# Order of TensorE's work in a recurrence tick, and where the attention's split queries and keys are copied

## What was changed

- TensorE's tick is reordered: `RU` (reads) goes up behind `RV`; `TR` (turn) goes from the head of the tick to behind the first turned states; `corrections` goes behind `turn_solved`. The list of banks, ScalarE's and VectorE's orders follow; on VectorE `rvmat` comes before the second `advanced` and `rumat` before the third.
- A wait of TensorE for a count that it has already waited for is left out (`until`), in both halves.
- Lead: units 11 to 15 are prepared at tick -3 rather than -10; ScalarE masks before it drains; loads of the fourth keys, values, `vtok` and the unit matrices are issued up front, the last from a separate 32x32 array.
- Attention: the high keys are written by ScalarE to one row half per head, and copied to the other by GpSimd (by ScalarE for the first batch); low keys are only written in rows 0 to 63, with zeros in rows 64 to 127, written once. VectorE starts on each head as soon as its high part is there. The `qk` products come before the mixer's pieces in their step, and three of them in earlier steps.

```diff
-        fills += [(x, n) for x, n in [("TR", a), ("UT", y), ("LV", m), ("L", a)] + [("N", f) for f in small_units(k)] +
-                  [("RV", a), ("TA", m), ("RU", y), ("ST", s), ("U", s), ("WT", m), ("Y", y)] if live(n)]
+        fills += [(x, n) for x, n in [("UT", y), ("LV", m), ("L", a)] + [("N", f) for f in small_units(k)] +
+                  [("RV", a), ("RU", y), ("TA", m), ("TR", a), ("ST", s), ("WT", m), ("U", s), ("Y", y)] if live(n)]
...
-    late = {-LEAD + 10: (11, 16), 0: (16, 19), 1: (19, 22), 2: (22, 25), 3: (25, 28)}
+    late = {-3: (11, 16), 0: (16, 19), 1: (19, 22), 2: (22, 25), 3: (25, 28)}
...
+            reached = {}
+            def until(signal, count):
+                if reached.get(signal.name, 0) < count:
+                    reached[signal.name] = count
+                    pe.wait_ge(signal, count)
...
             for k in ticks:                          # TensorE
-                if live(a):
-                    turn(a)
                 if live(y):
                     turn_corrections(y)
...
                 if live(a):
                     scores(a, "RV")
+                if live(y):
+                    reads(y)
                 if live(s):
                     advance(s, 1)
                 if live(m_):
                     solve(m_)
                 if live(s):
                     advance(s, 2)
-                if live(y):
-                    reads(y)
+                    turn_states(s, False)
+                if live(a):
+                    turn(a)
                 if live(s):
-                    turn_states(s, False)
                     advance(s, 3)
                     turn_states(s, True)
-                    corrections(s)
                 if live(m_):
                     turn_solved(m_)
+                if live(s):
+                    corrections(s)
                 if live(m_):
                     moves(m_)
...
-                if live(s):                          # VectorE
-                    advanced(s, 1)
                 if live(a):
                     masked(rvmat[:, a % RING, 0:HEADS[g], :], ("RV", a), HEADS[g])
+                if live(s):
+                    advanced(s, 1)
+                if live(y):
+                    masked(rumat[:, y % 2, 0:HEADS[g], :], ("RU", y), HEADS[g])
                 if live(s):
                     advanced(s, 2)
                     advanced(s, 3)
                 if live(n):
                     prep_prefix(n)
-                if live(y):
-                    masked(rumat[:, y % 2, 0:HEADS[g], :], ("RU", y), HEADS[g])
...
-        at = {2: ("q", 0, 0), 3: ("k", 0, 0), ATT - 1: ("q", 0, 1), ATT + 1: ("k", 0, 1),
+        at = {1: ("q", 0, 0), 2: ("k", 0, 0), 3: ("k", 0, 1), ATT - 1: ("q", 0, 1),
               ATT + 6: ("q", 1, 0), ATT + 10: ("k", 1, 0), ATT + 12: ("q", 1, 1), ATT + 14: ("k", 1, 1)}
...
+        def own_half(x, el):
+            return 0 if x == "q" else el
...
+            for s in dup_pos:                        # GpSimd, high keys of batches 1 to 3
+                for el in range(2):
+                    pool.wait_ge(qk_hi, 2 * qk_pos[s] + el + 1)
+                    m = nc.gpsimd.tensor_copy(kh[(1 - el) * HD:(2 - el) * HD, el, hs], f(kh[el * HD:(el + 1) * HD, el, hs]))
+                m.then_inc(doubled, 1)
...
                 for el in range(2):                  # ScalarE
-                    for top in range(1 if x == "q" else 2):
-                        m = cp(dst[top * HD:(top + 1) * HD, el, :], o[el * HD:(el + 1) * HD, 0:HALF], ACT.Copy)
-                m.then_inc(free_a, 1)
+                    to = own_half(x, el)
+                    m = cp(dst[to * HD:(to + 1) * HD, el, :], o[el * HD:(el + 1) * HD, 0:HALF], ACT.Copy)
+                    if x == "k" and a == 0:
+                        m = cp(dst[(1 - to) * HD:(2 - to) * HD, el, :], o[el * HD:(el + 1) * HD, 0:HALF], ACT.Copy)
+                    m.then_inc(qk_hi, 1)
+                act.wait_ge(qk_hi, 2 * qk_pos["qk", a, x, pair, h] + 2)
+                act.sem_inc(free_a, 1)
...
+                        cp(kl[HD:P, :, :], ident[HD:P, 0:1].unsqueeze(2).to_broadcast([P - HD, 2, S]), ACT.Copy, scale=0.0).then_inc(cast, 1)
...
                 for el in range(2):                  # VectorE
-                    for to in ((1,) if x == "q" else (0, 1)):
-                        fr = 0 if x == "q" else to
-                        m = v.tensor_tensor(lo[to * HD:(to + 1) * HD, el, hs], o[el * HD:(el + 1) * HD, 0:HALF],
-                                            f(hi[fr * HD:(fr + 1) * HD, el, hs]), ALU.subtract)
+                    fr = own_half(x, el)
+                    dve.wait_ge(qk_hi, 2 * qk_pos["qk", a, x, pair, h] + el + 1)
+                    m = v.tensor_tensor(lo[to * HD:(to + 1) * HD, el, hs], o[el * HD:(el + 1) * HD, 0:HALF],
+                                        f(hi[fr * HD:(fr + 1) * HD, el, hs]), ALU.subtract)
```

More of the change, by code:

```diff
@@ L273, in store_inverses @@
                 load_tinv(u, 0)
+            load_unit_matrices()
+            load_rmask(0)
+            load_values(0)
+            load_vtok(0)
+            load_keys(3)
+            load_rmask(1)
+            load_values(1)
+            load_values(2)
+            load_decay(3)
             for k in ticks:
                 y = k - 3
-                if k == -LEAD + 8:
-                    load_unit_matrices()
                 if k == INV0:
                     store_inverses(0)
-                if live(k + 2):
+                if k >= 0 and live(k + 2):
                     load_rmask(k + 2)
                 q, i = divmod(k + LEAD + 5, PER)
-                if i == 0 and PW <= q < NG:
+                if i == 0 and PW + 1 <= q < NG:
                     load_decay(q)
                 q, i = divmod(k + LEAD + 4, PER)
-                if i == 0 and 3 <= q < NG:
+                if i == 0 and 4 <= q < NG:
                     load_keys(q)
@@ L370, in _ @@
                         pool.wait_ge(full, pos["L", a - PF] + 1)
+                    else:
+                        pool.wait_ge(hm_in, 16)
                     spread(amask[0:RW[g], a % PF, 0:HEADS[g], :], pack1[0:RW[g], a // PER % P1, a % PER, AVEC, :], g).then_inc(am_ready, 1)
@@ L398, in bank @@
                     if prev in a_pos:
-                        pe.wait_ge(free_a, a_pos[prev] + 1)
+                        until(free_a, a_pos[prev] + 1)
                     else:
-                        pe.wait_ge(free_v, v_pos[prev] + 1)
+                        until(free_v, v_pos[prev] + 1)
                 return rot[i % RING]
             def from_v(step):
-                pe.wait_ge(free_v, v_pos[step] + 1)
+                until(free_v, v_pos[step] + 1)
             def from_a(step):
-                pe.wait_ge(free_a, a_pos[step] + 1)
+                until(free_a, a_pos[step] + 1)
             def cols(t, rows, n, w):
@@ L417, in small @@
                 o = bank(("N", f))
-                pe.wait_ge(amn_ready, f + 1)
+                until(amn_ready, f + 1)
                 for c in range(CPB):
@@ L428, in turn @@
                 o = cols(bank(("TR", a)), P, 4, R)
-                pe.wait_ge(scaled, a + 1)
+                until(scaled, a + 1)
                 for x in (KEY, BVEC, AVEC):
@@ L571, in _ @@
                 if k == 0:
-                    pe.wait_ge(consts_in, 3 * 16)
+                    until(consts_in, 3 * 16)
                 if k == 2:
-                    pe.wait_ge(zeroed, 2)
-                if live(a):
-                    turn(a)
+                    until(zeroed, 2)
                 if live(y):
@@ L619, in zero, with mask_small @@
                 cp(t, hm[:, 0:1].to_broadcast(list(t.shape)), ACT.Copy, scale=0.0).then_inc(zeroed, 1)
+            def mask_small(f):
+                u, g = unit(f)
+                R, nh = RW[g], HEADS[g]
+                act.wait_ge(scaled, f + 1)
+                if f >= PF:
+                    act.wait_ge(full, pos["N", f - PF] + 1)
+                for j in range(nh):
+                    last = cp(amaskn[0:R, f % PF, j, :], pack1[0:R, f // PER % P1, f % PER, AVEC, :], ACT.Copy, scale=hm[0:R, j:j + 1])
+                last.then_inc(amn_ready, 1)
+            zero(carry[:, :, :].rearrange("p x e -> p (x e)"))
             for k in range(-LEAD - 1, NUNIT + 3):
                 a, m_, s, y = k, k - 1, k - 2, k - 3
[L623 to L629, removed]
                 if live(y):
@@ L637, in _ @@
                     cp(alv[:, m_ % 2, 0:nh, D:2 * D], own_heads(got(("LV", m_)), nh), ACT.Copy).then_inc(free_a, 1)
+                if k < -1:
+                    for f in small_units(k + 1):
+                        mask_small(f)
                 for f in small_units(k):
@@ L652, in _ @@
                         .then_inc(free_a, 1)
+                if live(a):
+                    u, g = unit(a)
+                    R, nh = RW[g], HEADS[g]
+                    o = got(("TR", a))
```

(41 more changed lines are left out.)

50 lines of the change are left out of this document (20 added, 30 removed).

## The computation

```python
for t in range(S):                                   # recurrence, for every (b, h)
    y[t] = r[t] @ state
    Sa = state @ a[t]
    state = state * w[t][:, None] - outer(Sa, b[t]) + outer(v[t], k[t])
# mixture of attention experts, x = y as (B, S, 320)
for e in range(4):
    q, k, v = x @ wq[e], x @ wk[e], x @ wv[e]
    out += gate[e] * (softmax_causal(q @ k.T / 8) @ v @ wo[e])     # gate: softmax of the top 2 of x @ w_gate
# mixers
h = relu(x.T @ w_tok1) @ w_tok2;   u = x + h.T
y = u + relu(u @ w_ch1) @ w_ch2
```

## The kernel as it stood

| | us |
|---|---|
| median of three executions | 1299.51 |
| their range | 1299.27 to 1306.89 |
| profiled execution, its own time | 1309.0 |
| span of the profile | 1307.2 |
| TensorE busy (share of the span) | 1157.9 (89%) |
| VectorE busy | 656.2 (50%) |
| ScalarE busy | 482.1 (37%) |
| GpSimd busy | 328.6 (25%) |
| mean granted TensorE clock | 0.95 of full speed |

### Its profile

The page is one execution under the profiler, slowest core; times in us unless marked ns, Lnnn a source line. Parts: engine busy times, 40 slices in busy tenths (PEclk is TensorE's granted clock), DMA queues, the critical chain, the costliest instruction groups (busy, mean ns, idle before and its releaser), DMA issues.

```text
span 1307.2 us, 30682 instructions
## 1 busy us (share of the span) xinstructions
PE 1157.9 (89%) x11950; PEld 1003.6 (77%) x11950; DVE 656.2 (50%) x1788; ACT 482.1 (37%) x1403; POOL 328.6 (25%) x552
## 2 busy tenths in 40 slices
PE   2179999999999999997768988999889998899998
PEld 0157888888888888877556877888878887789898
DVE  7675666666665455443663344533445424444211
ACT  4343444444444233324442333433344333433211
POOL 4247748449485471000620000000000000000000
PEclk9968999999999999996789989999899998999999
DMA  7563373463633413132211000010000010000000
GB/s 152 139 140 92 82 165 100 112 155 96 148 109 80 111 46 87 49 87 75 65 70 37 1 1 11 11 44 4 1 11 11 2 47 1 11 1 11 11 11 21
DMA packets 124928, 78.72 MB, mean 60 GB/s; under 512 B 92684, under 2 KB 117252, under 8 KB 124788
## 3 DMA queue, kind: packets, MB, share of 16 engines
q1 hardware_dynamic: 124788, 76.76, 23.0%
HBM read 62.58 MB, written 14.16 MB: 59 GB/s over the span
## 4 chain that ended last, share of the span: by engine, by line
PE 42%; DVE 6%; ACT 5%; issue 2%; DMA 0%; SPq 0%; ACTq 0%; DVEq 0%
PE bank L1025 21%; PE ybank L1025 10%; PE bank L1170 3%; ACT qks L1307 2%; DVE qks L1427 2%; PE bank L1155 2%; PE sbank L1144 2%; PE sbank L1145 1%; DVE mx L1462 1%; PE ybank L1246 1%; ACT probs L1320 1%; DVE h L1481 1%; ACT h L1327 1%; DVE on L1475 1%; PE bank L1183 0%
## 5 line engine op out<-in xcount | busy, mean ns | idle before, releaser
L1025 PE MATMUL bank<-us,wc 128*128 128x256 f32 x1152 | 163.1, 297 | 1.3 <-DVE h L1481 1.3
L1025 PEld LDWEIGHTS bank<-us,wc 128*128 128x128 f32 x1152 | 153.8, 203 | 3.6 <-DVE h L1481 2.0
L1025 PE MATMUL ybank<-wc,h 128*128 128x320 f32 x864 | 149.3, 321 | 0.0
L1481 DVE SCALAR_TENSOR_TENSOR h<-bank,h 128x512 fp32r<-128x512 f32 x72 | 49.8, 691 | 189.4 <-ACT h L1327 189.4
L1025 PEld LDWEIGHTS ybank<-wc,h 128*128 128x128 f32 x864 | 132.9, 195 | 0.2
L1320 ACT ACTIVATE probs<-sbank,nm 128x128 f32<-128x128 f32 (+5 forms) x84 | 53.3, 634 | 163.2 <-DVE nm L1463 163.2
L729 DVE SCALAR_TENSOR_TENSOR stt<-cbank,total,bd 120x120 f32<-120x120 f32 (+1 forms) x198 | 67.1, 339 | 60.6 <-PE cbank L506 50.5
L1427 DVE TENSOR_TENSOR qks<-bank,qks 64x384 fp32r<-64x384 f32 x96 | 53.3, 555 | 73.4 <-ACT qks L1307 72.6
L384 POOL TENSOR_TENSOR invs<-invs,outer 128x31 f32<-128x31 f32 (+15 forms) x155 | 86.4, 557 | 12.1
L1327 ACT ACTIVATE h<-bank 128x512 fp32r<-128x512 f32 x72 | 43.0, 597 | 119.0 <-PE bank L1025 116.7
L379 POOL TENSOR_TENSOR outer<-mats,invs 128x31 f32<-128x31 f32 (+15 forms) x155 | 81.2, 524 | 21.9 <-DMA invs<-in_ident 12.5
(11 more groups left out here) (152 smaller groups left out, 2633.0 us busy)
## 6 DMA issues: line engine op xcount, KB each, us to landing
pack<-in_em SPq DMA_DIRECT2D x17, 720.0 KB, 6.5
rmask<-in_rz SPq DMA_DIRECT2D x60, 180.0 KB, 2.6
pack<-in_em SPq DMA_DIRECT2D x60, 120.0 KB, 2.3
decay<-in_wz SPq DMA_DIRECT2D x17, 255.0 KB, 3.4
vtok<-in_vn SPq DMA_DIRECT2D x6, 640.0 KB, 5.0
probs<-x_scratch SPq DMA_DIRECT2D x4, 960.0 KB, 5.3
out<-yst SPq DMA_DIRECT2D x24, 160.0 KB, 1.9
x_scratch<-ystage SPq DMA_DIRECT2D x60, 60.0 KB, 1.6
```

The source lines that it names most:

```text
L1025: m = nc.tensor.matmul(o, l, rr, start=first and n == 0, stop=last and n == len(pairs) - 1)
L1481: v.scalar_tensor_tensor(h2[:, i % 3, 1, :, :], o, 0.0, f(h2[:, i % 3, 0, :, :]), ALU.max, ALU.subtract)\
```

## Forecast, written ahead of the run

The prediction took TensorE to bound the kernel in the ticks and summed 1299.5 - 30 (ticks) - 13 (attention) - 4 (lead) + 2 (zeros) = 1254.5 us. It predicted 1254 us, 1230 to 1279 in 8 cases of 10.

## Timing with the edit

New time over old: 0.9579, so faster.

| | before | after |
|---|---|---|
| median, us | 1303.05 (1299.27 to 1306.89) | 1247.63 (1246.48 to 1250.86) |
| ratio, 95% interval | | 0.9579 [0.9536, 0.9621] |
| profiled execution: own time, span | 1309.0, 1307.2 | 1250.86, 1249.1 |
| TensorE busy, share of the span | 1157.9, 89% | 1121.2, 90% |
| VectorE, ScalarE, GpSimd busy | 656.2, 482.1, 328.6 | 647.2, 468.8, 340.1 |

What follows compares the result with a forecast made beforehand.

Steps and rivals of the forecast that it cites:

- TensorE bounds the kernel: In the recurrence's ticks, TensorE was taken as the limit: busy 49.97 of 50 us, VectorE only 33.41.
- three fewer changes of tile shape: In each recurrence tick, nine switches become six on TensorE, saving 0.45 us a tick, 30 us over 66 ticks.
- The price of a change of shape: On TensorE in the ticks, one switch between tile shapes was estimated at 0.15 us from timeline gaps.
- The attention's 13 us: In attention, 32 of 96 VectorE operations dropped (18 us) and `qk` issued earlier were counted as 13 us back.
- the 27.0 us at score products: In attention, score products sat idle 27.0 us for VectorE's low queries and keys.
- Issuing the query and key products earlier: In attention, `qk` ahead of mixer work was counted as a gain, within the 13 us for attention.
- The lead: Before the ticks, taking the preparation of five units out of the way was to give about 4 us.
- TensorE's waits for counts already reached: On TensorE, the dropped waits were already met, so leaving them out was given nothing.
- The zeros: At the start, writing the zeros was to cost ScalarE about 2 us.
- The rival named: In the ticks, `rumat` ahead of the third `advanced` adds 36 us, about 1320 us; slower by over 1% given 0.04.

## Looking back

### Why the total was right and its steps were not

Predicted were 1254 us, measured 1247.6 (from 1303.05): the right side and inside the range, by luck in the total. The ticks of the recurrence were put 28 us too high and attention 35 us too low, and the two errors nearly cancel. The main cause of the gain is attention: its shorter copies of queries and keys took away long waits of TensorE and the slow clock behind them.

**The step that failed: "TensorE bounds the kernel" in the ticks, so that three fewer changes of tile shape would give "0.45 us a tick, 30 us over 66 ticks".** (Tile shape is the part of TensorE's array, in rows by columns, that one product uses, such as 120 by 120 or 120 by 32.) The ticks gained 1.9 us in all, and none at full clock (7.56 us a tick before, 7.59 after). With the tick's old order put back alone, the kernel took 1248.7 us, 1.1 more than the changed one and within the noise. What I read as a bound, TensorE busy 49.97 of 50 us, was two things that ended together: TensorE's own work, and a path through VectorE, which scaled the last output and only then formed `phi`, the operand of the next tick's first advance. In the ticks looked at, 0.94 us pass from the end of the output's products to that advance, under both orders. The old order had a turn beside the value products in them; the new order moved the turn away, and TensorE's weight loads then waited for `phi`, 20.4 us in 58 ticks or 0.35 us a tick, which is about the size of the saving. I looked at the chain of advances inside the tick, and not at what releases the first of them. When VectorE formed `phi` before scaling the output, and nothing else was changed, the kernel took 1220.5 us, 27 less, and the ticks 29.8 us less.

**The price of a change of shape came out a third lower than estimated.** I estimated 0.15 us from gaps in the timeline. With `phi` first, nine changes a tick take 7.48 us and six take 7.19 us: 0.10 us each, if the whole difference is theirs. The Trainium skill, in "TensorEngine Tiling (Array Packing)", Key Properties, says that changing the tiling mode drains TensorE; the trace agrees, with gaps of about 0.2 us between products of two shapes, against 0.14 us between neighbours of the whole shape and 0.02 us between neighbours with 32 output rows.

**The attention's 13 us were 48.5 us; this is the main cause of the result.** The mechanism, fewer and shorter copies of split queries and keys, was right and its size wrong. With the old copies put back alone, the kernel took 1273.2 us, 25.6 us more, although the new order of the products still hid part of their waits; under the old order the short copies take the three rounds from 512.5 to 465.9 us. A key product's way from the start of its copies to its scores took 4.5 us, four copies on ScalarE and then four subtractions on VectorE; with short copies, the two engines and GpSimd side by side, it takes 1.85. I missed two terms:

- the clock. A round before had three long waits, of 2.63, 3.25 and 4.05 us, and the mean granted clock over 8 us behind them was 0.84, 0.85 and 0.79, partly at 1.2 GHz instead of 2.4; behind a wait of 1.36 us with short copies it was 1.00. A round ran at 0.96 before and at 1.00 (once 0.99) after, and of the 13.4 us that it gained, 6.2 are the same products run faster. The Trainium skill, in "TensorE: Matmul & The Clock Gate", What's actually happening, says that the engine's activity sets the gate; the traces agree: the clock fell behind the long waits, and in two of the three rounds after, with 7.2 us outside matmuls and no wait above 2.16 us, it never fell. In the third it fell once, to 0.57 over 4 us, behind the same wait of 2.16 us.
- waits booked elsewhere. I priced only the 27.0 us at score products that VectorE's operations ended, and halved them. Another 10.4 us before the same products were put down to ScalarE, most of them one wait of 3.25 us a round that stood behind VectorE's subtractions too, and other products waited 5.4 us more for the same subtractions.

**Issuing the query and key products earlier, ahead of mixer work, was counted as a gain, and is a loss beside short copies.** With these products put back where they stood, and nothing else, the kernel took 1240.1 us, 7.5 us less than the changed one: the earlier query product waits 2.15 us a round for the split of its input. With long copies the new order gives 19.7 us over the rounds. It hid waits that the short copies remove by themselves.

**Smaller terms.** The lead gave 7.8 us rather than 4: VectorE starts to invert at 36.8 us instead of 42.2. Which of its edits did it was not tried. TensorE's waits for counts already reached were predicted to cost nothing; with all of them issued again the kernel took 1248.4 us, 0.8 more and within the noise. The zeros, put at 2 us, are one ScalarE operation of 1.48 us; what it costs the kernel was not measured alone.

**The rival named, the mask `rumat` on VectorE ahead of the third advance's copy,** did not come: between the weight loads of the third and the fourth advance a tick measured 0.96 us before and 0.93 after. The idea behind it, that a chain through VectorE hides the saving, was right at another link. The prediction had it only as a loss, with 0.04 for slower by over 1%; a saving that is hidden and costs nothing had no line.

Left open: how the gain of the copies splits between their number, VectorE's earlier start and the move to GpSimd; the traces show all three, no run parts them.

### What to carry to other kernels

An engine that shows 99.9% busy can stand level with a path through another engine: before pricing work moved on it, follow what releases the first instruction behind each place from which work is taken, and put the operation that others wait for ahead of the one that nobody waits for. Price a long wait on TensorE twice, once as idle time and once as the clock behind it; here waits of 2.63 to 4.05 us were paid so each time, and the faster clock was 6.2 of the 13.4 us that a round gained. And of two remedies for one wait, measure each alone, since the second may only cost.

### What the runs showed of the hardware

- Waits of TensorE for a count already reached cost nothing that shows: 952 more instructions, 0.8 us on 1247.6, inside the spread of the executions.
- GpSimd casts a 64x384 float32 piece from on-chip memory in 503 ns, beside 485 ns for ScalarE's copy and 555 ns for VectorE's subtraction of that size, so it took its share at the pace of the other two.
- In each round before, TensorE had three long waits, of 2.63, 3.25 and 4.05 us, and ran partly at the lower clock behind each: 0.84, 0.85 and 0.79 over 8 us. With the last wait put back in another kernel the 8 us behind it ran at 0.70. Behind a wait of 1.36 us the clock stayed at 1.00. One of 2.15 us, the same in each round of the changed kernel, was followed by full speed in two rounds and by 0.57 over 4 us in the third.
- Ticks of the same products took 7.48 us with nine changes of tile shape and 7.19 us with six, once nothing else held them up.
